# The order of a level's r, its k and a tile's gate or lower half on VectorE in the riding steps

## What was changed

In every riding step, for the levels 2 to 6, `grow_k` is moved to stand right behind `grow_r`. Of the operation that stood between them, the lower half of a tile (levels 2, 4 and 6) or the gate of a tile (levels 3 and 5) now comes after both. No operation is added, removed or changed in size.

```diff
                     gated(g, 2 + s)
                     grow_r(i, 2)
+                    grow_k(i, 2)
                     gate_lo(g, 2 + s)
-                    grow_k(i, 2)
                     pick(i, 2)
                     whole(g, 3 + s)
                     grow_r(i, 3)
+                    grow_k(i, 3)
                     gated(g, 4 + s)
-                    grow_k(i, 3)
                     gate_lo(g, 4 + s)
                     pick(i, 4)
                     gated(g, 5 + s)
                     grow_r(i, 4)
+                    grow_k(i, 4)
                     gate_lo(g, 5 + s)
-                    grow_k(i, 4)
                     pick(i, 8)
                     whole(g, 6 + s)
                     lower(9)
                     grow_r(i, 5)
+                    grow_k(i, 5)
                     gated(g, 7 + s)
-                    grow_k(i, 5)
                     gate_lo(g, 7 + s)
                     pick(i, 16)
                     lower(10)
                     gated(g, 8 + s)
                     grow_r(i, 6)
+                    grow_k(i, 6)
                     gate_lo(g, 8 + s)
-                    grow_k(i, 6)
```

## What the kernel has to compute

```python
# r, k, v, w: (4, 8, 768, 48), u: (8, 48)
for t in range(S):
    kt, vt, rt, wt = (k[:, :, t], v[:, :, t], r[:, :, t], w[:, :, t])
    cur = np.einsum('bhd,bhe->bhde', u[None] * kt, vt)
    y[:, :, t] = np.einsum('bhd,bhde->bhe', rt, state + cur)
    state = wt[:, :, :, None] * state + np.einsum('bhd,bhe->bhde', kt, vt)
# x: (3072, 384), w_in: (384, 2048), w_out: (2048, 384)
h = x @ w_in
x = np.where(h > 0, h, np.exp(np.minimum(h, 0)) - 1) @ w_out
h = x @ w_in2
out = (h / (1 + np.exp(-1.702 * h))) @ w_out2
```

## Baseline

| | |
|---|---|
| time, median of 3 runs | 948.71 us |
| time of the profiled execution | 950.05 us |
| span of the profiled execution | 947.9 us |
| TensorE matmul (PE) busy | 912.9 us, 96% |
| TensorE weight load (PEld) busy | 836.3 us, 88% |
| VectorE (DVE) busy | 686.9 us, 72% |
| ScalarE (ACT) busy | 524.2 us, 55% |
| TensorE's share of the chain that ended last | 87% |
| `update_r`, whole form (L859, 128x1536) | mean 1.75 us |
| `update_k`, whole form (L865, 128x768) | mean 0.95 us |
| `gate_lo` (L1088) | mean 0.56 us |
| `gated` (L1083) | mean 0.56 us |

### Its profile

How to read it: one execution, slowest core, us unless ns; L and a number is a source line. 1 busy time by engine, 2 the same in 40 slices (tenths; PEclk the granted TensorE clock), 3 DMA queues, 4 the chain that set the end, 5 groups by cost and what they waited for, 6 DMA issues and landing times.

```text
span 947.9 us, 25383 instructions
## 1 busy us (share of the span) xinstructions
PE 912.9 (96%) x10960; PEld 836.3 (88%) x10960; DVE 686.9 (72%) x1211; ACT 524.2 (55%) x976; POOL 38.1 (4%) x66
## 2 busy tenths in 40 slices
PE   3589999999999999999999999999999999999997
PEld 3489999999999999999999998888888888888886
DVE  8878686686685765866855789876776867767765
ACT  4557746647646557456466766544544445445443
POOL 1251000000000000000000000000000000000000
PEclk8689999999999999999999999999999999999999
DMA  6453221221403212212004330010100100200000
GB/s 173 113 156 93 59 53 27 58 53 27 101 10 72 63 27 58 53 26 58 28 3 131 117 115 27 29 39 1 34 34 1 45 23 1 67 1 1 34 1 34
DMA packets 18682, 48.49 MB, mean 51 GB/s; under 512 B 2992, under 2 KB 6960, under 8 KB 18576
## 3 DMA queue, kind: packets, MB, share of 16 engines
q1 hardware_dynamic: 16480, 41.63, 16.1%
q0 software_dynamic: 1616, 4.89, 1.8%
q10 hardware_dynamic: 480, 0.40, 0.2%
HBM read 36.29 MB, written 9.44 MB: 48 GB/s over the span
## 4 chain that ended last, share of the span: by engine, by line
PE 87%; DVE 4%; ACT 3%; DMA 3%; issue 2%; POOL 0%; DVEq 0%; ACTq 0%; POOLq 0%; SPq 0%
PE psum L1620 21%; PE psum L1627 20%; PE psum L1538 19%; PE psum L1551 18%; PE psum L1311 3%; DMA x_raw<-x_y 2%; PE psum L1272 1%; PE psum L1388 1%; DVE faded L938 1%; PE psum L1353 1%; DVE state L941 1%; ACT arena L517 1%; ACT arena L519 1%; PE psum L1346 1%; DMA arena<-r_channels_dram 1%
## 5 line engine op out<-in xcount | busy, mean ns | idle before, releaser
L1538 PE MATMUL psum<-x_all,w_split 128*128 128x384 f32 x1152 | 226.6, 340 | 5.6 <-DVE x_all L953 3.9
L1551 PE MATMUL psum<-g_all,w_split 128*128 128x384 f32 x1152 | 224.5, 338 | 0.0
L1538 PEld LDWEIGHTS psum<-x_all,w_split 128*128 128x128 f32 x1152 | 201.0, 189 | 9.5 <-issue 7.5
L1551 PEld LDWEIGHTS psum<-g_all,w_split 128*128 128x128 f32 x1152 | 199.8, 188 | 2.4
L626 ACT ACTIVATE g_all<-eg 128x384 fp32r<-128x384 f32 x128 | 67.2, 525 | 110.3 <-DVE eg L1083 110.1
L1083 DVE SCALAR_TENSOR_TENSOR eg<-eg,psum 128x384 f32<-128x384 f32 x128 | 71.1, 555 | 77.1 <-ACT eg L596 77.0
L1005 DVE TENSOR_TENSOR gate<-expo,psum 128x512 f32<-128x512 f32 x96 | 65.8, 685 | 74.8 <-ACT expo L606 74.7
L606 ACT ACTIVATE expo<-psum 128x512 f32<-128x512 f32 x96 | 57.3, 597 | 101.2 <-PE psum L1620 100.4
L1620 PE MATMUL psum<-x_even,w_split 128*128 128x512 f32 x432 | 104.8, 395 | 0.0
L1088 DVE TENSOR_TENSOR g_all<-eg,g_all 128x384 fp32r<-128x384 f32 x128 | 72.0, 563 | 43.2 <-ACT g_all L626 42.6
L1620 PE MATMUL psum<-x_all,w_split 128*128 128x512 f32 x384 | 99.1, 390 | 0.0
(11 more groups left out here) (140 smaller groups left out, 1184.5 us busy)
## 6 DMA issues: line engine op xcount, KB each, us to landing
v_sb<-v_tokens_dram SPq DMA_DIRECT2D x8, 576.0 KB, 4.5
x_scratch<-x_y SPq DMA_DIRECT2D x8, 576.0 KB, 4.2
x<-x_scratch SPq DMA_DIRECT2D x6, 768.0 KB, 5.3
arena<-w_channels_dram SPq DMA_DIRECT2D x14, 288.0 KB, 5.5
arena<-k_channels_dram SPq DMA_DIRECT2D x14, 288.0 KB, 4.6
arena<-r_channels_dram SPq DMA_DIRECT2D x14, 288.0 KB, 4.7
x_y<-weights_dram SPq DMA_DIRECT2D x8, 384.0 KB, 3.5
w_place<-weights_dram SPq DMA_DIRECT2D x8, 384.0 KB, 3.5
```

The source lines that it names most:

```text
L1538: mm = pe.matmul(hidden(f), w_tile(f, lo, m * P), xx, start=n == 0, stop=n == 3 * KT - 1)
L1551: mm = pe.matmul(acc(to, m), w_tile(f, lo, (KT + m) * P), gg, start=f == 0 and n == 0, stop=f == NF - 1 and n == 2)
```

## Expected

TensorE was taken to bound the riding steps. Gains of 0.88 us (first step) and 1.1 us (last six) summed to at most 2.0 us, taken as 1.7, giving 947.0 us, range 945.9 to 948.6.

## Timing with the edit

Change in run time: +0.19%.

The changed kernel took 950.78 us (median of 22 runs, 949.19 to 953.84), the kernel before, run beside it, 949.28 us (22 runs, 947.59 to 951.36). The ratio is 1.0019, with a 95% interval of 1.001 to 1.0027: a small loss, 1.5 to 1.8 us, where a gain of 1.7 us had been forecast.

What follows compares the result with a forecast made beforehand.

Steps and rivals of the forecast that it cites:

- what moves later should cost nothing: Fourth riding step: the gate of tile 4 starts some 0.95 us later, leaving about 3 us before the up product.
- similar room before their down products: Riding steps: lower halves put later were said to have room like the gate's about 3 us, so no cost.
- The gain in the first step: Level 2 of the first riding step: k and the level come 0.88 us earlier, all of it reaching TensorE.
- The gain in the later steps: Last six riding steps: 18 levels idle 5.6 us, 4.5 us of it openings; about 1.1 us of waiting removed.
- The strongest way to the other side: Later gates and lower halves delay ScalarE's and VectorE's chain; TensorE waits some 0.5 us in seven steps, 3.5 us lost.

## Afterwards

### Why the prediction was wrong

**The main cause.** The change lost in one place, level 2 of the first riding step. There the lower half of tile 2 went behind k and fell on GpSimd's work, which in that step makes lower halves of the first layer's weights, four pieces to a tile. It took 2.8 to 3.0 us instead of 0.95, all later work of VectorE moved back with it, and level 3's k came late. With the new order in the first step alone the kernel took 950.25 us against 948.23 (ratio 1.0019, the same as for the whole change). Level 2 came 0.3 to 0.5 us earlier there, level 3 sat idle for 2.36 us until its k was done, and it stood 8.2 us behind level 2 instead of 5.9 to 6.0: 1.7 to 2.0 us lost over the two levels against kernels with the old order there. With the new order in the later steps alone there was no loss (948.03 against 948.23 us, ratio 0.9991). With GpSimd made to wait until that lower half is done, it took 0.54 us and level 3 stood 6.2 us behind level 2, so GpSimd's work is what stretched it; that kernel's time, 948.68 against 948.73 us with a ratio of 0.9997 to 1.002, is too coarse to show the recovery by itself.

**What else lay in the loss is open.** In the profiled execution of the changed kernel, TensorE stopped inside level 2 for 2.71 us at a place without a wait, and the granted clock behind the stop was 0.50; level 3 stood 10.2 us behind level 2, and the late k was hidden in that. With the new order in the first step alone there was no stop, but the granted clock fell to 0.56 to 0.59 behind level 3's wait, and level 4 came another 1.6 us later. Neither is needed for a loss: in the trace with two loads moved neither is there, level 3 waits for the same 2.36 us, and the change cost 949.84 against 948.12 us. How often they come in the timed runs is not recorded. They may be why the sum does not close: 1.7 to 2.0 us lost and some 1.1 us gained in the later steps would leave less than 1 us of loss, and 1.5 to 1.8 us were measured.

**The step that failed: "what moves later should cost nothing", with the lower halves having "similar room before their down products".** It failed twice. The room was read in the fourth riding step, where GpSimd has no arithmetic; in the first one GpSimd makes lower halves of weights in parallel, and the same lower half took 0.54, 0.95 or 2.8 to 3.0 us there by where it fell on that work. And the room was measured to the wrong reader. The down product did not matter much (TensorE waited 0.2 us for the lower half where the first step alone was changed). The costly reader was VectorE itself: the mask copy, the gate of tile 3, and through that gate ScalarE's high part, the next lower half, r and k of level 3.

**The gain in the first step: 0.88 us forecast, 0.3 to 0.5 us measured.** The forecast put k in the lower half's place at k's old length of 0.95 us. In that place it took 1.35 us, in every kernel with the new order there, with GpSimd still at the tile before. The row that the forecast rested on showed such a stretch already: the lower half took 0.95 us at that place and 0.56 us on average.

**The gain in the later steps: 1.1 us forecast, 1.1 us found in the trace.** The idle time ahead of the 18 levels fell from 5.6 to 4.5 us, which is 18 openings of 0.25 us. That term of the forecast was right. The six steps together were 432.1 to 433.5 us long in five traces with the new order there and 433.7 to 435.7 us in three with the old one; the three with the same old order differ by more than the gain, so these lengths do not show its size. In timed runs the gain is not shown beyond their spread: with the new order in the later steps alone the ratio was 0.9991, with 1.0003 as the upper end of the interval.

**The strongest way to the other side.** The forecast's main rival named the right kind of path (later gates and lower halves push the chain of the following tiles until TensorE waits). That its 950.5 us came near the measured time is luck: it had 0.5 us in each of seven steps, and GpSimd had no part in it. What the traces show is some 2.3 us between two levels of one step, and no such wait in the others.

**The range.** The forecast was 947.0 us; with 945.9 to 948.6 us its range lay about the gain, around a median of three runs for the kernel before; 22 runs put that median 0.6 us higher, and single runs of the same kernel spread over 3.8 us. The ratio of 1.0019 falls in the class that had the chance of 0.53, within 0.2%, but on the side of a loss.

### What to carry to other kernels

Work out the price of a move in the order of an engine in every stage that the line of code runs in, and above all in one where another engine does arithmetic beside it: a length read in one stage need not hold in another. When an operation is put later, its first reader is often the next operation of its own engine; follow that one to the next wait of the engine that bounds the time, not only the operation's named consumer. A gap that an operation just fits into, here between two batches of GpSimd's work, is a resource: moving something else into it can cost more than the wait that it removes.

### What the runs showed of the hardware

**An operation of VectorE can stand behind a whole batch of GpSimd's.** Both operations here have two inputs in SBUF. In three traces the lower half's record begins 0.14 to 0.31 us before GpSimd's first piece and ends some 0.42 us after the last of the four pieces, at 2.78 to 2.99 us in all (64.37 to 67.19 us, with GpSimd from 64.51 to 66.77, in the kernel with the new order in the first step alone). That is not so everywhere. In the kernel before, a lower half later in the same step was let in between the second and the third of four pieces (timeline, each piece by itself):

```profile
70.46 1.38 POOL L473 TENSOR_TENSOR w_split<-arena,w_split 128x192 fp32r<-128x192 f32 x1
71.30 0.95 DVE L1088 TENSOR_TENSOR g_all<-eg,g_all 128x384 fp32r<-128x384 f32 x1
71.80 0.91 POOL L473 TENSOR_TENSOR w_split<-arena,w_split 128x192 fp32r<-128x192 f32 x1
```

It ended 0.41 us after the second piece, and the third took 0.91 us, where a piece with nothing beside it takes 0.59. In all eight traces the r of level 2 got in between the third and the fourth piece of a batch, and the fourth took 2.11 to 2.12 us. How far ahead a record begins does not tell it clearly either. The k of level 2, 0.53 us or more ahead of GpSimd in the old order, was not held (0.94 to 0.95 us), and GpSimd's batch then took 2.54 us instead of 2.26 (new order in the later steps alone against the first step alone); the r of level 3, 0.32 us ahead, was not held (1.75 us); the lower half, at most 0.31 us ahead, was. What decides between one piece and the whole batch is not shown. The Trainium skill, in "SBUF — State Buffer", section "SBUF: two separate sides", says that a VectorE instruction with two SBUF inputs contends with a GpSimd instruction that reads SBUF, that whichever comes first holds the shared pair for its whole instruction, and that the other is blocked. The traces agree that one engine's instruction blocks the other's, and do not show the ports. They differ from it in two points at that lower half: its record began first and it was held all the same, and it was held through four GpSimd instructions in a row and not one.

**A stop inside a run of small products.** In the changed kernel's trace TensorE stopped for 2.71 us after 54 of level 2's 96 weight loads, and for 0.25 us at the same place where GpSimd had been moved; in the two other kernels with the new order there it did not. One packet of the queue that the profile calls "instruction" moved between 64 and 66 us in the changed kernel's trace, ahead of the end of the stop, with the DMA engines 89% busy in those 2 us; in the kernel before, such a packet moved between 62 and 64 us, ahead of level 2. In both stops TensorE went on about 1.6 us after that packet ended (66.08 and 67.69 us; 64.42 and 65.98 us). That would fit a late part of TensorE's program, which is not shown. The stop is not needed for the loss: two kernels without it in their traces had ratios of 1.0019 and 1.0015.

**The granted clock behind a wait.** It fell to 0.50 (1.2 GHz) between 68 and 70 us behind the 2.71 us stop. Behind level 3's wait of 2.36 us it fell to 0.56 and 0.59 (74 to 78 us) in the trace with the new order in the first step alone, and stayed at 1.00 behind a wait of the same length in the trace with the loads moved as well. So a wait's own length is not all that it can cost, and one trace does not tell whether it will.
